# Block 0's substitution in bursts of all four batches, with split emptying and the keys in two transfers

### What is the reference?

```python
k_n = k / (norm(k) + 1e-6)
for t in range(S):
    y[:, :, t] = einsum('bhd,bhde->bhe', q[:, :, t], state)
    v_old = einsum('bhde,bhd->bhe', state, k_n[:, :, t])
    state = state + beta[:, :, t] * einsum('bhd,bhe->bhde', k_n[:, :, t], v[:, :, t] - v_old)
h = x @ w_in;  g = where(h > 0, h, exp(min(h, 0)) - 1);  x = g @ w_out      # first layer
h = x @ w_in2; g = h / (1 + exp(-1.702 * h));            y = g @ w_out2     # second layer
```

### What does the change do?

Each solve and each sweep of block 0 becomes one burst of the four batches (two PSUM banks, batches 0 and 1 in one, 2 and 3 in the other). The first bank is emptied by ScalarE, the second by VectorE, for solves and sweeps alike. The mask's sign is turned, so that the sweep adds; for the first bank TensorE adds v itself, by products with the identity, ahead of the wait for the solve. The products between the steps go; 16 instead of 20 stand before the first solve and 1 before the solve of row 1. The gramQ stages are spread over the substitution one by one. The keys of every block come in two transfers of half the heads, and the products wait for their half.

```diff
@@ -33,7 +33,7 @@
 
 
 CREDIT = 1
-MASKS = 10
+MASKS = 11
 CONSTS_POOL, CONSTS_DVE = MASKS + 3, 3
 BANKS = 3
 CLEARS = 3
@@ -125,22 +125,33 @@
     read += [("lanes", 0)] + [("norms", n) for n in (1, 2)] + [("lanes", 1), ("lanes", 2)] + [("values", b) for b in ALL]
     read += [("clear", n) for n in range(CLEARS)]
     read += [("columns", r) for r in column_groups(23)] + [("inverse", n) for n in range(2)] + [("place", n) for n in range(SUBS)]
-    read += [("solve", (0, first)), ("solve", (0, second)), ("gramQ", 0)]
-    for r, now in (1, (1,)), (2, (2, 3)), (3, (4, 5, 6, 7)):
-        read += [("sweep", (r, first)), ("sweep", (r, second)), ("solve", (r, first)), ("solve", (r, second))]
-        read += [("gramQ", j) for j in now]
-    read += outputs
+    waiting = iter(range(2 * PAIRS // 4))
+    for r in range(SUBS):
+        for stage in ("sweep", "solve") if r else ("solve",):
+            read += [(stage, (r, first)), (stage, (r, second)), ("gramQ", next(waiting))]
+    read += [("gramQ", j) for j in waiting] + outputs
 
     filled = keys + [("gramQ", j) for j in range(4)] + [("solve", (0, first)), ("solve", (0, second))]
     for r in range(1, SUBS):
-        filled += [("sweep", (r, first)), ("sweep", (r, second)), ("solve", (r, first)), ("solve", (r, second))]
+        filled += [("sweep", (r, first)), ("sweep", (r, second))]
         if r > 1:
             filled += [("gramQ", 2 * r), ("gramQ", 2 * r + 1)]
+        filled += [("solve", (r, first)), ("solve", (r, second))]
     return read, states, filled + outputs + states
 
 
 FIRST_STAGES, FIRST_STATES, FIRST_FILLS = make_first_block()
 FIRST_EMPTIED_BY = {**EMPTIED_BY, "gramK": "dve", "gramQ": "dve"}
+for chain in ("solve", "sweep"):
+    FIRST_EMPTIED_BY.update({(chain, HALVES[0]): "act", (chain, HALVES[1]): "dve"})
+
+
+def emptier(emptied_by, stage, i):
+
+    own = (stage, i[1]) if isinstance(i, tuple) else stage
+    return emptied_by.get(own, emptied_by.get(stage))
+
+
 
 
 @dataclass
@@ -153,13 +164,13 @@
 
     def __post_init__(self):
         self.of = {x: n for n, x in enumerate(self.slots)}
-        self.by = {e: [self.of[x] for x in self.stages if self.emptied_by.get(x[0]) == e] for e in ("act", "dve")}
+        self.by = {e: [self.of[x] for x in self.stages if emptier(self.emptied_by, *x) == e] for e in ("act", "dve")}
         self.before = [max((m for m in range(n) if self.banks[m] == self.banks[n]), default=None)
                        for n in range(len(self.slots))]
 
     def read(self, x):
 
-        who = self.emptied_by[x[0]]
+        who = emptier(self.emptied_by, *x)
         return who, self.by[who].index(self.of[x]) + 1
 
 
@@ -231,7 +242,7 @@
     return int(sum(products(*x) for x in stages))
 
 
-FILLERS = {("solve", (0, HALVES[0])): 20}
+FILLERS = {("solve", (0, HALVES[0])): 16, ("solve", (1, HALVES[0])): 1}
 
 
 def halves(s):
@@ -352,7 +363,8 @@
         bank = [*slot, y_ps[1], y_ps[2], *h_ps]
 
         consts_pool, consts_dve = sem("consts_pool"), sem("consts_dve")
-        kt_in, k_in, v_in, q_in, beta_in = sem("kt_in"), sem("k_in"), sem("v_in"), sem("q_in"), sem("beta_in")
+        kt_in = [sem("kt_in_first"), sem("kt_in_second")]
+        k_in, v_in, q_in, beta_in = sem("k_in"), sem("v_in"), sem("q_in"), sem("beta_in")
         n2_ready, root_ready, tiny_ready = sem("n2_ready"), sem("root_ready"), sem("tiny_ready")
         quotient_ready, root_refined, norm_ready = sem("quotient_ready"), sem("root_refined"), sem("norm_ready")
         norm_eps_ready, rnorm_ready = sem("norm_eps_ready"), sem("rnorm_ready")
@@ -439,7 +451,9 @@
                 if it:
                     sp.wait_ge(slot_filled, filled_before(it - 1) + 1 + max(
                         n for n, x in enumerate(table(it - 1).slots) if x[0] in ("gramK", "gramQ", "resid")))
-                sp.dma_start(kq_t[:, :, 0, :], k_t[it, :, :, :]).then_inc(kt_in, 16)
+                for n, arrived in enumerate(kt_in):
+                    pairs = slice(n * PAIRS // 2, (n + 1) * PAIRS // 2)
+                    sp.dma_start(kq_t[:, pairs, 0, :], k_t[it, :, pairs, :]).then_inc(arrived, 16)
 
             def load_attention(it):
 
@@ -526,8 +540,9 @@
         def _(pool):
             nc.gpsimd.memset(half_power[:], 0.5).then_inc(consts_pool, 1)
             nc.gpsimd.memset(ident[:], 0.0).then_inc(consts_pool, 1)
-            nc.gpsimd.memset(mask[:], 1.0).then_inc(consts_pool, 1)
-            pool.wait_ge(consts_pool, 3)
+            nc.gpsimd.memset(mask[:, 0, :], -1.0).then_inc(consts_pool, 1)
+            nc.gpsimd.memset(mask[:, 1, :], 1.0).then_inc(consts_pool, 1)
+            pool.wait_ge(consts_pool, 4)
 
             nc.gpsimd.affine_select(out=ident[:], in_=ident[:], compare_op=ALU.not_equal, fill=1.0, base=0,
                                     pattern=[[1, P]], channel_multiplier=-1).then_inc(consts_pool, 1)
@@ -536,15 +551,15 @@
             by_block = mask[:, 0, :].rearrange("p (a i j) -> p a i j", a=2, j=SUB)
             nc.gpsimd.affine_select(out=by_block, in_=by_block, compare_op=ALU.is_gt, fill=0.0, base=1 - HALF,
                                     pattern=[[0, 2], [-SUB, 2], [-1, SUB]], channel_multiplier=1).then_inc(consts_pool, 1)
-            pool.wait_ge(consts_pool, 6)
+            pool.wait_ge(consts_pool, 7)
             nc.gpsimd.affine_select(out=by_block, in_=by_block, compare_op=ALU.is_gt, fill=0.0, base=HALF + SUB,
                                     pattern=[[0, 2], [SUB, 2], [0, SUB]], channel_multiplier=-1).then_inc(consts_pool, 1)
-            pool.wait_ge(consts_pool, 7)
-            nc.gpsimd.affine_select(out=by_block, in_=by_block, compare_op=ALU.is_gt, fill=1.0, base=1 - HALF,
+            pool.wait_ge(consts_pool, 8)
+            nc.gpsimd.affine_select(out=by_block, in_=by_block, compare_op=ALU.is_gt, fill=-1.0, base=1 - HALF,
                                     pattern=[[0, 2], [-SUB, 2], [0, SUB]], channel_multiplier=1).then_inc(consts_pool, 1)
-            pool.wait_ge(consts_pool, 8)
+            pool.wait_ge(consts_pool, 9)
             nc.gpsimd.memset(mask[0:HALF, 0, 0:HALF], 0.0).then_inc(consts_pool, 1)
-            nc.gpsimd.memset(mask[0:HALF, 0, HALF:P], 1.0).then_inc(consts_pool, 1)
+            nc.gpsimd.memset(mask[0:HALF, 0, HALF:P], -1.0).then_inc(consts_pool, 1)
             nc.gpsimd.memset(tinv_t[:], 0.0).then_inc(consts_pool, 1)
             nc.gpsimd.memset(state[:], 0.0).then_inc(consts_pool, 1)
             nc.gpsimd.memset(k_sb[:, B * HD:], 0.0).then_inc(consts_pool, 1)
@@ -586,7 +601,7 @@
                     rows, heads = slice(SUB * sub, SUB * sub + SUB), slice(16 * part, 16 * part + 16)
                     emptied(act, *(("gram", 8 * part + 7) if it else ("gramK", 3)), it)
                     nc.scalar.mul(g_src[rows, :, heads], gq[own_block(sub)[0], heads, 0, own_block(sub)[1]].rearrange("p h i -> p i h"),
-                                  -1.0).then_inc(g_src_ready, 1)
+                                  1.0).then_inc(g_src_ready, 1)
                 if stage == "clear":
 
                     first, second, third = (slice(SUB * n, SUB * n + SUB) for n in range(SUBS - 1))
@@ -616,8 +631,8 @@
                     if i in rows_placed("act", it):
                         nc.scalar.copy(tinv_t[rows, :, rows],
                                        inv_src[rows, :, :].rearrange("p t h -> p h t")).then_inc(tinv_ready["act"], 1)
-                if stage == "solve":
-                    ps, (r, batches) = filled(act, "solve", i, it), i
+                if stage in ("solve", "sweep") and emptier(table(it).emptied_by, stage, i) == "act":
+                    ps, (r, batches) = filled(act, stage, i, it), i
                     for b in batches:
                         last = nc.scalar.copy(u_sb[SUB * r:SUB * r + SUB, b * H:(b + 1) * H, 0:D],
                                               ps[SUB * b:SUB * b + SUB, 0:HD].rearrange("p (h e) -> p h e", e=D))
@@ -836,7 +851,13 @@
                     nc.vector.tensor_tensor(u_sb[:, heads, 0:D], v_sb[:, heads, :],
                                             ps[:, 0:HD].rearrange("p (h e) -> p h e", e=D),
                                             ALU.subtract).then_inc(slot_read_dve, 1)
-                if stage == "sweep":
+                if stage == "solve" and emptier(table(it).emptied_by, stage, i) == "dve":
+                    ps, (r, batches) = filled(dve, "solve", i, it), i
+                    for b in batches:
+                        last = nc.vector.tensor_copy(u_sb[SUB * r:SUB * r + SUB, b * H:(b + 1) * H, 0:D],
+                                                     ps[SUB * b:SUB * b + SUB, 0:HD].rearrange("p (h e) -> p h e", e=D))
+                    last.then_inc(slot_read_dve, 1)
+                if stage == "sweep" and emptier(table(it).emptied_by, stage, i) == "dve":
 
                     ps, (r, batches) = filled(dve, "sweep", i, it), i
                     rows = slice(SUB * r, SUB * r + SUB)
@@ -845,7 +866,7 @@
```

(52 more changed lines are left out.)

### What does the profiler show before the change?

The page is one execution under the profiler, slowest core; times in us unless marked ns, Lnnn a source line. Parts: engine busy times, 40 slices in busy tenths (PEclk is TensorE's granted clock), DMA queues, the critical chain, the costliest instruction groups (busy, mean ns, idle before and its releaser), DMA issues.

```text
span 1015.2 us, 23263 instructions
## 1 busy us (share of the span) xinstructions
PE 976.9 (96%) x9598; PEld 795.2 (78%) x9598; DVE 625.0 (62%) x1512; ACT 486.7 (48%) x760; POOL 65.5 (6%) x38
## 2 busy tenths in 40 slices
PE   5599989899999999999999999999999999999998
PEld 4477868678788877788878788878778878888887
DVE  6957789544687743667754668753568754433433
ACT  5346655653554453464443465353365454344422
POOL 4002200330010000020000020000020000000000
PEclk7699999999999999999999999999999999999999
DMA  9036767767675754775754767665766565577662
GB/s 316 33 87 229 263 225 265 244 216 231 194 197 161 225 156 135 224 216 156 243 157 120 251 201 192 185 184 140 222 201 196 165 168 153 141 220 199 188 197 67
DMA packets 71016, 191.93 MB, mean 189 GB/s; under 512 B 8192, under 2 KB 16384, under 8 KB 69376
## 3 DMA queue, kind: packets, MB, share of 16 engines
q1 hardware_dynamic: 70912, 190.44, 61.7%
HBM read 160.53 MB, written 29.88 MB: 188 GB/s over the span
## 4 chain that ended last, share of the span: by engine, by line
PE 88%; DVE 7%; ACT 2%; issue 2%; DMA 1%; ACTq 0%; SPq 0%; DVEq 0%
PE y_ps L1130 37%; PE h_ps L1111 36%; PE slot L1071 3%; PE slot L956 2%; PE slot L1040 1%; PE slot L1024 1%; PE y_ps L940 1%; DVE lanes L808 1%; DVE inv_lane L814 1%; PE slot L1050 1%; ACT w_hl L641 1%; PE slot L959 1%; PE slot L1081 1%; DVE w_hl L874 1%; DVE u_sb L846 1%
## 5 line engine op out<-in xcount | busy, mean ns | idle before, releaser
L1130 PE MATMUL y_ps<-g_hi,w_hl 128*128 128x512 f32 x1152 | 365.0, 398 | 1.9 <-DVE g_lo L899 1.9
L1111 PE MATMUL h_ps<-x_hi,w_hl 128*128 128x512 f32 x1152 | 357.2, 394 | 3.3 <-DVE g_sb L885 2.4
L1111 PEld LDWEIGHTS h_ps<-x_hi,w_hl 128*128 128x128 f32 x1152 | 212.6, 188 | 48.7 <-issue 5.3
L1130 PEld LDWEIGHTS y_ps<-g_hi,w_hl 128*128 128x128 f32 x1152 | 211.4, 188 | 48.5 <-DVE g_lo L899 2.5
L657 ACT CAST g_hi<-g_sb 128x512 fp32r<-128x512 f32 x192 | 119.5, 622 | 264.1 <-DVE g_sb L890 146.8
L1130 PE MATMUL y_ps<-g_lo,w_hl 128*128 128x512 f32 x576 | 225.1, 391 | 0.0
L1111 PE MATMUL h_ps<-x_lo,w_hl 128*128 128x512 f32 x576 | 221.1, 391 | 0.0
L899 DVE TENSOR_TENSOR g_lo<-g_sb,g_hi 128x512 fp32r<-128x512 f32 x192 | 132.8, 692 | 103.3 <-ACT g_hi L657 101.8
L890 DVE TENSOR_TENSOR g_sb<-h_ps,e_sb 128x512 f32<-128x512 f32 x96 | 66.0, 688 | 106.9 <-ACT e_sb L652 105.8
L1130 PEld LDWEIGHTS y_ps<-g_lo,w_hl 128*128 128x128 f32 x576 | 108.5, 188 | 23.6
L1111 PEld LDWEIGHTS h_ps<-x_lo,w_hl 128*128 128x128 f32 x576 | 108.2, 188 | 22.7
(11 more groups left out here) (127 smaller groups left out, 828.8 us busy)
## 6 DMA issues: line engine op xcount, KB each, us to landing
w_hl<-w_parts SPq DMA_DIRECT2D x320, 384.0 KB, 3.3
w_parts<-w_hl SPq DMA_DIRECT2D x32, 768.0 KB, 4.7
kq_t<-k_t SPq DMA_DIRECT2D x6, 1024.0 KB, 6.6
w_raw<-w_in SPq DMA_DIRECT2D x32, 192.0 KB, 2.6
w_raw<-w_out SPq DMA_DIRECT2D x32, 192.0 KB, 3.4
kq_t<-q_t SPq DMA_DIRECT2D x6, 1024.0 KB, 6.5
v_sb<-v_tok SPq DMA_DIRECT2D x6, 768.0 KB, 5.9
k_sb<-k_tok SPq DMA_DIRECT2D x6, 768.0 KB, 6.5
```

Of the source, the lines that this page charges most:

```text
L1111: last = nc.tensor.matmul(h_ps[s % 2][:], w_hl[:, 0, ring, w, c * P:(c + 1) * P], x[:, m, c, :], start=(c, n) == order[0], stop=(c, n) == ...
L1130: last = nc.tensor.matmul(y_ps[c][:], w_hl[:, 1, ring, w, cols], g[:, g_buffer(s), :], start=f == 0 and n == 0, stop=f == FC - 1 and n == 2)
```

### What were the times without the change?

| what | value |
|---|---|
| measured time, median of 3 (range) | 1016.64 us (1015.9 to 1016.82) |
| profiled execution, its own time | 1016.9 us |
| profiled execution, span | 1015.2 us |
| TensorE busy, share of the span | 96% |
| TensorE busy, first four fortieths of the span, in tenths | 5, 5, 9, 9 |
| share of the chain that ended last: TensorE, VectorE, ScalarE | 88%, 7%, 2% |
| keys of block 0: issue to first use, on that chain | 1.11 us, for 6.39 us |
| keep_busy ahead of the first solve, on that chain | 36.45 us, for 11.85 us, 40 records |
| TensorE idle ahead of the first gramK | 2.06 us, ended by the keys' transfer |

### What was predicted before the run?

Block 0's attention waits were taken to be paid in full, with TensorE setting the pace behind it. Substitution 3.0 us plus keys 0.9 us made 3.9 us off 1016.64, predicting 1012.7 us, between 1010.8 and 1015.2.

### Did it help?

About level: a run takes 0.18% more time than it did.

| | before | after |
|---|---|---|
| measured time, median of 20 (range) | 1016.5 us (1015.56 to 1017.62) | 1018.39 us (1016.48 to 1020.13) |
| profiled execution, its own time | 1016.9 us | 1017.06 us |
| profiled execution, span | 1015.2 us | 1015.3 us |
| TensorE busy, first four fortieths, in tenths | 5, 5, 9, 9 | 4, 4, 6, 9 |
| the outputs (yT) start | 65.78 us | 64.84 us |

The kernel became slower: the ratio is 1.0018, with a 95% interval of 1.0011 to 1.0025. The profiled execution of after is the third quickest of its 20, and that of before had pauses of its own in later blocks: 1.26 us at 391.57 us, and 0.53 us at 231.72 us where the kernel after has 0.15. So the two spans come out nearly equal, though the kernel after is 1.71 us behind when the second step begins, while the medians are 1.9 us apart. What the change did is read from the first 80 us.

A forecast was written before the change was run, and what follows sets the result against it.

The forecast's parts named there:

- An earlier start carries through to the end: Block 0: its attention's waits are paid in full, TensorE sets the pace behind it, so time saved there shortens the total.
- The substitution's six steps shrink from 15.57 to 12.5 us: Block 0, first sweep to outputs: halved emptying (1.13 us) and bursts of 0.9 us make steps of 2.1 us, saving 3.0.
- The keys in two transfers give 0.9 us: Start of block 0: VectorE finishes its sources before ScalarE, which ends at 16.13 us; at most 1.2 us, 0.9 counted.
- The first sweep starts where it did: Block 0: four fewer products before the first solve bring nothing, as VectorE's work until about 50.2 us sets the sweep's start.
- The way to the other side: Block 0: without products between steps TensorE idles, its clock falls to 0.50, later work takes twice as long: 1018.0 us.

### Why was the prediction wrong?

**The main cause.** TensorE runs out of instructions in block 0: in the changed kernel it pauses four times, for 0.40, 1.06, 1.43 and 1.28 us between 57 and 76 us, 4.17 us in all, where the kernel before has one pause of 0.43 us. The records behind the pauses stand exactly 256 apart in its stream of products, weight loads and waits, whatever those are (a record is one of these as the trace lists it; numbers 1217, 1473, 1729 and 1985, counted from its first; the pause of the kernel before is at 1985 too), and each pause ends 2.1 to 2.9 us after a 16.4 KB packet of the instruction queue. With 128 records of small products put into the idle time ahead of the substitution, the changed kernel had two pauses left there, of 0.43 and 0.42 us, and took 1013.43 us in the one execution made, instead of 1018.39; with 256 such records the pauses were back at the same products, and it took 1017.84 us. With half the records in the bursts for the same columns (the odd heads' substitution left out) no pause stood there, and it took 1014.88 us. So the gain that was forecast is there in good part when TensorE has its instructions.

The Trainium skill, "Runtime: NRT & Kernel Launch", section "Instruction fetch mechanics", says that instructions come in blocks of 16 KiB, 256 instructions, and that the cost of crossing into the next is mostly hidden. The trace agrees on the size, with its 16.4 KB packets and pauses 256 records apart; here the crossing is not hidden, at up to 1.43 us each in the changed kernel.

**Point by point.**

- *An earlier start carries through to the end.* This is the step that failed. The outputs started 0.94 us earlier. But outputs and states, which the change does not touch, then met the pauses of 1.43 and 1.28 us: the first product of the layers came 0.87 us later than before, the second step's products 1.71 us later. The median rose by 1.9 us. The sum counted what each product takes and put the bringing of the instructions at nothing.
- *The substitution's six steps shrink from 15.57 to 12.5 us.* They took 15.25 us, from 49.59 to 64.84, so this term of 3.0 us gave 0.32. The mechanism was there, and its parts were mis-sized: a step is 2.24 us, not 2.1, because a burst takes about 0.98 us until the emptying starts and the handover back to TensorE 0.14 us, where 0.9 and 0.05 were put. Six such steps are 13.4 us. The sweep of row 2 was 0.22 us slower, and the pauses made two solves 0.61 and 0.96 us longer. 13.44 + 0.22 + 0.61 + 0.96 is 15.23 us. The pauses took more of the forecast than the sizes did.
- *The keys in two transfers give 0.9 us.* The size was right: the lanes' transpose started at 16.55 instead of 17.37 us, 0.82 us, and with one transfer again the kernel took 1019.89 us. The way was another, so this is partly luck. The forecast had VectorE finish its sources first and ScalarE last, at 16.13 us; ScalarE ended at 15.53 and VectorE last, at 16.52, because its four sources took 4.91 us instead of 2.66. The first two took 1.52 and 2.09 us while GpSimd was at work (until 14.80 us), the last two 0.60 each behind it; in the kernel before VectorE's sources began at 14.67 us, and GpSimd ended at 14.88. That GpSimd slows them is not tested.
- *The first sweep starts where it did, the keys apart.* Right within 0.2 us: 49.59 against 50.21 us, 0.62 earlier.
- *The way to the other side, the granted clock falling to 0.50, at 1018.0 us.* The time came out there, but not by this. In the profiled execution the granted clock was 1.00 from 40 to 80 us, and the pauses stand there all the same. Its mean over the whole execution was 0.988. Three of the 20 executions had that mean, and they took 1017.06, 1017.95 and 1018.41 us; the other 17 had 0.979 to 0.986, and their median is 1018.42. So the kernel is slower without a lower clock too; what a dip adds to the other executions, some 0.5 us by these medians, no trace shows. With the 128 records in front the granted clock was 0.77 from 48 to 52 us and 0.81 from 52 to 56, which made VectorE wait 1.01 us instead of 0.40 for the solve of row 1. That is 0.6 us, and this was the quickest execution of all.

**Why the kernel before escapes.** Its substitution held TensorE 15.57 us for the same work with products without a use, 0.63 us each on its chain, between the steps. Its stream is cut at the same record numbers: it reached numbers 961, 1217, 1473 and 1729 at 54.88, 58.73, 64.00 and 68.00 us. The packets lie 0.3 to 0.8 us behind the first three of these times (in the windows 55.3 to 55.6, 59.4 to 59.7 and 64.2 to 64.5 us), and there is no pause. The one behind 68.00 us comes late, at 71.2 to 71.5, and there the pause of 0.43 us follows. The changed kernel reached number 961 at 54.35 us, had its packet 1.1 us behind that, and was through the 256 records at 57.09, in 2.7 us instead of 3.8: that is its first pause. The next three stretches of 256 took it 4.28, 4.15 and 5.08 us, longer than the 3.8 that the kernel before passed without a pause, but the packet came 2.6 to 4.2 us behind the time at which TensorE had gone on. So the first pause goes with the quicker pass through the bursts, and the larger ones with late packets. With 128 records put in front, the kernel before took 1015.07 us, so it had no more than about 1.4 us to gain in this way, against 3.6 to 5 us for the changed kernel.

**What stays open.** No run tells what sets the moment at which the next packet is asked for, and so why it comes late behind a pause: the size of the larger pauses was measured and not derived. No run put the products between the steps back into the changed kernel, which would show whether they alone spare the kernel before. The shift by 128 was timed once; its trace shows the second step's products 3.7 us earlier than in the changed kernel, which bears the time out.

### What carries over to other kernels?

When a stretch is shortened by packing many small products into bursts, count its instructions as well as its columns. Pauses put down to issue that stand an equal number of records apart point to the stream running dry and not to the data; packets of the instruction queue just ahead of their ends bear it out. Look for them behind the changed part too, since work that was not touched may pay, as the outputs and states did here. To test it, shift the stream by part of that number in idle time, and by the whole of it as a control.

### What did the runs show of the hardware?

A shift by 128 records of idle products moved one and the same program from a median of 1018.39 us to 1013.43 in one execution (3.6 us between the profiled executions), and 256 moved it back to 1017.84: here the place of a program in its instruction stream was worth 0.35 to 0.5%. Pauses for instructions in the changed kernel and its variants lasted 0.40 to 1.70 us and stood whole multiples of 256 records apart. Two of VectorE's copies into lanes took 1.52 and 2.09 us while GpSimd was at work and the next two 0.60 each behind it, with the cause not tested. The changed kernel's 20 executions spread over 3.65 us where those before spread over 2.06; what makes the spread is not shown.
